# Where the running attention state is decayed and summed: a diagonal matmul on TensorE, or a multiply-add on VectorE

**Profile.** One profiled execution on the slowest core, in us unless ns is written; L12 is line 12 of the kernel. 1 busy time (PEld: TensorE's weight loads), 2 busy tenths in 40 slices (PEclk: granted clock), 3 DMA queues, 4 the chain that ended last, 5 costly groups with the idle time before them and its releaser, 6 DMA issues.

```text
span 716.8 us, 16281 instructions
## 1 busy us (share of the span) xinstructions
PE 669.3 (93%) x6415; PEld 641.5 (89%) x6415; DVE 450.9 (63%) x1098; ACT 203.1 (28%) x420; POOL 169.8 (24%) x185
## 2 busy tenths in 40 slices
PE   6889999745999999999999999999999999999995
PEld 5779989635899999999999999999999999999995
DVE  7736655786856876686768577756876683362230
ACT  5212224402312411331152115212411341152121
POOL 6957775403003101110111022002101131011001
PEclk9999998857999999999999999999999999999998
DMA  8987784105005001400410041005001314000000
GB/s 204 252 234 216 198 278 175 47 1 190 19 1 210 34 2 54 156 33 0 157 51 33 0 179 41 22 0 208 33 0 62 147 52 191 0 1 34 1 1 33
DMA packets 18049, 63.65 MB, mean 89 GB/s; under 512 B 3280, under 2 KB 7120, under 8 KB 15952
## 3 DMA queue, kind: packets, MB, share of 16 engines
q0 software_dynamic: 5376, 34.61, 13.1%
q1 hardware_dynamic: 9168, 23.61, 12.1%
q10 hardware_dynamic: 3456, 4.72, 1.9%
HBM read 53.49 MB, written 9.44 MB: 88 GB/s over the span
## 4 chain that ended last, share of the span: by engine, by line
PE 89%; DVE 6%; issue 2%; POOL 1%; DMA 1%; ACT 0%; POOLq 0%; SPq 0%; DVEq 0%
PE bank L1144 24%; PE bank L1146 23%; PE bank L1145 23%; PE bank L989 4%; PE bank L1013 3%; PE bank L1007 2%; PE bank L1049 1%; PE bank L1058 1%; PE bank L1108 1%; PE bank L1068 1%; PE bank L1032 1%; PE bank L1140 1%; PE bank L1036 1%; DVE above L733 1%; DVE above L728 1%
## 5 line engine op out<-in xcount | busy, mean ns | idle before, releaser
L414 POOL DMA_INDIRECT raw<-in_w,w_row x16 | 17.6, 1098 | 235.0 <-issue 129.8
L450 POOL DMA_INDIRECT out<-ot,idsc x24 | 26.8, 1115 | 190.5 <-ACT ot L585 188.0
L1144 PE MATMUL bank<-hh,w2h 128*128 128x384 f32 x192 | 66.6, 347 | 1.4 <-DVE w2l L961 1.4
L1144 PE MATMUL bank<-xh,w1h 128*128 128x384 f32 x192 | 67.8, 353 | 0.0
L1146 PE MATMUL bank<-xh,w1l 128*128 128x384 f32 x192 | 64.7, 337 | 0.0
L1146 PE MATMUL bank<-hh,w2l 128*128 128x384 f32 x192 | 64.5, 336 | 0.0
L1145 PE MATMUL bank<-xl,w1h 128*128 128x384 f32 x192 | 64.5, 336 | 0.0
L1145 PE MATMUL bank<-hl,w2h 128*128 128x384 f32 x192 | 64.4, 336 | 0.0
L894 DVE TENSOR_TENSOR hl<-tmp_c,hh 128x384 fp32r<-128x384 f32 x48 | 26.8, 558 | 56.9 <-ACT hh L570 56.9
L567 ACT ACTIVATE tmp_a<-bank 128x384 f32<-128x384 f32 x48 | 23.6, 492 | 130.2 <-PE bank L1146 130.2
L557 ACT ACTIVATE hh<-bank 128x384 fp32r<-128x384 f32 x64 | 31.5, 493 | 77.0 <-PE bank L1146 76.9
(11 more groups left out here) (182 smaller groups left out, 1714.4 us busy)
## 6 DMA issues: line engine op xcount, KB each, us to landing
rk<-in_rk SPq DMA_DIRECT2D x48, 192.0 KB, 3.7
kv<-in_kv SPq DMA_DIRECT2D x24, 384.0 KB, 5.1
x_rows<-ysb ACTq DMA_DIRECT2D x24, 192.0 KB, 3.5
given_m<-in_m SPq DMA_DIRECT2D x3, 1152.0 KB, 10.9
given_m<-in_m_out SPq DMA_DIRECT2D x1, 1152.0 KB, 16.1
out<-ot,idsc POOLq DMA_INDIRECT x24, 2.6
xg<-x_rows,idg POOLq DMA_INDIRECT x21, 3.1
raw<-in_w,w_row POOLq DMA_INDIRECT x16, 7.8
```

The lines of the kernel that those rows point to most:

```text
L414: g.indirect_dma_start(out=raw[i][:], out_offset=None, in_=(w1_d, w2_d)[i], in_offset=bass.IndirectOffsetOnAxis(ap=w_row[:, 0:1], axis=0), ...
L450: g.indirect_dma_start(out=out_d, out_offset=bass.IndirectOffsetOnAxis(ap=idsc[:, j:j + 1], axis=0), in_=ot[:, j, :], in_offset=None, boun ...
L1144: pe.matmul(out, wh_, ah, start=first, stop=False)
```

**Starting point.**

| what | value |
|---|---|
| time, median of 3 runs | 719.68 us (717.58 to 720.1) |
| the profiled execution: its own time, its span | 718.56 us, 716.8 us |
| TensorE busy, whole span | 669.3 us (93%) |
| 60 to 90 us, busy: PE, DVE, ACT, POOL | 30.00, 18.88, 8.33, 22.89 us |
| one unit in that stretch (L1032 starts at 88.07, next at 92.91 us) | 4.84 us |
| one unit without `grow` (L989 starts at 125.02, next at 129.13 us) | 4.11 us |
| in a unit of that stretch, DVE | L652 1.29, L617 1.22, L646 0.56 us |
| in a unit of that stretch, POOL | L388 0.99, L392 1.27, L398 1.56 us |
| granted TensorE clock, 90 to 120 us and 60 to 90 us | 0.89 and 1.00 of 2.4 GHz |

**Reference program.**

```python
B, H, S, D = 4, 8, 768, 48
for t in range(S):
    kt, vt, rt = k[:, :, t], v[:, :, t], r[:, :, t]
    cur = einsum('bhd,bhe->bhde', u * kt, vt)
    y[:, :, t] = einsum('bhd,bhde->bhe', rt, state + cur)
    state = w[None, :, :, None] * state + einsum('bhd,bhe->bhde', kt, vt)
# then, on the 3072 rows of y: each of 8 experts takes 384 rows, relu(x @ w1[e]) @ w2[e];
# max of three x @ w (relu), @ w_out
```

**Patch.** The state is kept in SBUF as float32, `state`, cleared by GpSimd at the start. `grow` only sums the chunk's own contribution, for every unit. VectorE, after the mask of the next unit, does four instructions of 128 x 48 per unit (20 units): state = state * w^128 + PSUM. ScalarE copies `blocks` from `state`. The left operand of `grow` is 64 columns wide where it was 48, so that the unused rows hold finite numbers. The eight ScalarE instructions that made `fade` go, as do 128 diagonal matmuls.

```diff
+        state = at("state", [ROWS, B, NP, D], F32, (place[0] + 63) // 64 * 64)
-        fade = sb("fade", [ROWS, NP, D])
+            g.memset(state[:], 0.0).then_inc(s_set, 1)
...
             def block_state(u, b):
-                    act.wait_ge(s_stps, u + 1)
+                    act.wait_ge(s_state, u + 1)
                     act.wait_ge(s_yps, u + 1)
-                    a.copy(blocks[rows, b, :, par, :],
-                           bank[rows, 4 + 2 * (b % 2), 0:NP * D].rearrange("p (n d) -> p n d", d=D)).then_inc(s_block, 1)
+                    a.copy(blocks[rows, b, :, par, :], state[rows, b, :, :]).then_inc(s_block, 1)
...
-                    a.activation(fade[rows_, n, :], ident[rows_, 64 * par:64 * par + D], ACT.Relu,
-                                 scale=powers[rows_, 7, 0, n:n + 1]).then_inc(s_fade, 1)
...
+            def update(u):
+                b = u % B
+                dve.wait_ge(s_stps, u + 1)
+                if u >= B:
+                    dve.wait_ge(s_block, 2 * (u - B) + 2)
+                for n in range(NP):
+                    ins = v.scalar_tensor_tensor(out=state[:, b, n, :], in0=state[:, b, n, :],
+                                                 scalar=powers[:, 7, 0, n:n + 1],
+                                                 in1=bank[:, 4 + 2 * (b % 2), n * D:(n + 1) * D],
+                                                 op0=ALU.mult, op1=ALU.add)
+                ins.then_inc(s_state, 1)
...
                 if n < NU:
                     mask(n)
+                if 1 <= n < NU - B + 1:
+                    update(n - 1)
...
             def grow(u):
                 if u >= 2:
-                    pe.wait_ge(s_block, u * 2 - 2)
+                    pe.wait_ge(s_state, u - 1)
...
-                if not first_chunk:
-                    for h in range(H):
-                        n, par = h // 2, h % 2
-                        pe.matmul(bank[64 * par:64 * par + D, where, n * D:(n + 1) * D], fade[:, n, :],
-                                  blocks[:, b, n, par, :], start=n == 0, stop=False, skip_group_check=True)
+                flat = kv[q][:].rearrange("p two h d -> p (two h d)")
                 for h in range(H):
                     n, par = h // 2, h % 2
-                    mm = pe.matmul(bank[64 * par:64 * par + D, where, n * D:(n + 1) * D], kv[q][:, 0, h, :], kv[q][:, 1, h, :],
-                                   start=first_chunk, stop=True, skip_group_check=True)
+                    mm = pe.matmul(bank[64 * par:64 * par + 64, where, n * D:(n + 1) * D], flat[:, h * D:h * D + 64],
+                                   kv[q][:, 1, h, :], start=True, stop=True, skip_group_check=True)
```

More of the change, by code:

```diff
@@ L261, in build @@
         s_stps = sem("state_summed")
-        s_fade = sem("fade_ready")
+        s_state = sem("state_updated")
         s_uw = sem("u_times_w_ready")
@@ L296, in build @@
         s_out = sem("out_stored")
-        N_SET = 18
+        N_SET = 19
         block = ctx.enter_context(nc.Block())
@@ L1021, in grow @@
                 b, q = u % B, u % Q
-                first_chunk = u < B
                 pe.wait_ge(s_knsc, u + 1)
                 if u >= 2:
-                    pe.wait_ge(s_block, u * 2 - 2)
+                    pe.wait_ge(s_state, u - 1)
                 where = 4 + 2 * (b % 2)
-                if u == B:
-                    pe.wait_ge(s_fade, 2 * NP)
-                if not first_chunk:
-                    for h in range(H):
-                        n, par = h // 2, h % 2
-                        pe.matmul(bank[64 * par:64 * par + D, where, n * D:(n + 1) * D], fade[:, n, :],
-                                  blocks[:, b, n, par, :], start=n == 0, stop=False, skip_group_check=True)
+                flat = kv[q][:].rearrange("p two h d -> p (two h d)")
                 for h in range(H):
                     n, par = h // 2, h % 2
-                    mm = pe.matmul(bank[64 * par:64 * par + D, where, n * D:(n + 1) * D], kv[q][:, 0, h, :], kv[q][:, 1, h, :],
-                                   start=first_chunk, stop=True, skip_group_check=True)
+                    mm = pe.matmul(bank[64 * par:64 * par + 64, where, n * D:(n + 1) * D], flat[:, h * D:h * D + 64],
+                                   kv[q][:, 1, h, :], start=True, stop=True, skip_group_check=True)
                 mm.then_inc(s_stps, 1)
```

**After the run.** The kernel now needs 0.76% less time.

The changed kernel takes 712.37 us (median of 20 runs, 709.33 to 721.2) against 718.13 us before (20 runs). The ratio is 0.9924, with a 95% interval of 0.9905 to 0.9943: 5.5 us less, between 4.1 and 6.8. Ratios and their intervals leave out slow executions, of which there were two among the 20 of the changed kernel. The profiled execution of the changed kernel took 710.49 us, with a span of 708.7 us; it is thus some 2 us under its median, and the two traces lie 8.1 us apart.

The account below looks back on a forecast made before the run. TensorE's full queue was taken to bound the attention: 7.8 us leave it and 2.6 us return, net 5.2 us less. With a little taken off the gain, the forecast was 714.9 us, range 711.3 to 718.3.

Parts of the forecast that it names:

- The pace: In the attention from 60 to 90 us, TensorE is busy 30.00 of 30.00 us and sets 4.84 us per unit.
- The bare saving: In TensorE's queue, the diagonal matmuls' 0.49 us leave each of 16 units, 7.8 us in all.
- this 0.49: In `grow`, the 16 sum instructions with 64 columns of weights were priced at 0.49 us, where they had taken 0.36.
- the queue's term: On TensorE, 7.8 us saved less 2.6 us given back by dearer sums: net 5.2 us less.
- The wider left operand: In the sums, loading 64 columns of weights instead of 48 gives back 0.13 us in 20 units, 2.6 us.
- VectorE's part: Four updates per unit take at most 0.2 us each, 0.8 us together, and hide; some 0.7 us stays idle.
- rightly said to fit: GpSimd works 3.82 us of a unit against a new period near 4.5 us, so it fits.
- the cleared state lies beside the start's path: At the kernel's start, clearing the state was said to lie off the path; no time was counted for it.
- The gaps in TensorE's stream and the clock after them: Gaps such as 1.60 us at 103 us, then half clock, may shift 2 or 3 us either way; counted as unchanged.

**Why the prediction was right, and which of its terms were not.**

The prediction was 714.9 us, 4.8 us less than the 719.68 us then known of the kernel before (the median of its three runs); measured were 712.37 against 718.13 us, 5.5 us less by the ratio. The main cause of the gain is the time that left TensorE's queue, 3.6 us of it net: in the steady stretch of the attention the matmuls that make the state's contribution (`grow`) fell from 0.85 to 0.60 us of a unit, and a unit from 4.84 to 4.58 us, in 16 units. TensorE is busy all of that stretch before and after, and everything later waits for it. With eight matmuls of the old size put back beside the new VectorE work, the ratio to the kernel before was 1.0023 (1.0000 to 1.0046), the gain gone. With the diagonal matmuls only deleted from the kernel before (which leaves the decayed state out of the result), it was 0.9900 (0.9862 to 0.9938), so the gain is there without any new work.

Point by point:

- The pace was rightly read: a TensorE that is busy 30.00 of 30.00 us, with units of equal length, gives back what is taken out of its queue.
- The bare saving was put too high. The prediction took the 0.49 us of the diagonal matmuls as gone and priced the 16 instructions of the sums that stay at 0.49 us with the wider operand, where they had taken 0.36: 0.36 us less a unit. They cost 0.60 us, so 0.25 less. The term that failed is this 0.49: 0.13 us of the old 0.49 belonged not to the diagonal matmuls but to whatever group comes first behind the scores. The scores use tiles of 64 rows and 128 columns of TensorE's array, the sums tiles of 128 rows and 48 or 64 columns. The wide sums took 0.47 us behind small matmuls of 128 rows and 48 columns, and 0.60 both behind the scores and behind a single matmul of 128 rows and 128 columns; the 48-column sums took 0.36 behind the diagonal matmuls and 0.49 behind the scores. So the queue's term was 16 x 0.25 - 4 x 0.11 = 3.6 us, not 5.2. The Trainium skill, page "TensorEngine Tiling (Array Packing)", section "Key Properties", states that changing the tiling mode drains the engine, and 0.13 us behind both other forms, with none between 48 and 64 columns, agrees with it.
- The wider left operand was priced right: 0.13 us a unit was expected, 0.11 measured, by 0.60 against 0.49 us with the operand at 48 columns again.
- VectorE's part was right: the four updates were put at 0.8 us at most and take 0.78; they hide. Doubled, they filled VectorE (30.00 of 30.00 us busy) and a unit stayed at 4.58 us, the kernel at 0.9932 (0.9907 to 0.9956) against 0.9924 without the doubling.
- GpSimd was rightly said to fit, though its work in a unit grew from 3.82 to 4.08 us (0.83 + 1.98 + 1.27), within a period of 4.58.
- That the cleared state lies beside the start's path was wrong. GpSimd's 0.73 us of clearing `state` come before its clearing of `blocks`, a VectorE copy beside them grew from 0.64 to 1.31 us, and the first scores started 0.66 us later (10.21 instead of 9.55 us; those of the fourth unit 0.87 us later). All six traces with the cleared state have them at 10.21 to 10.24 us, the three without at 9.54 to 9.55.
- The gaps in TensorE's stream and the clock after them were counted as unchanged, with 2 or 3 us either way. That was wrong for the pair of traces. There the attention ended 9.0 us earlier (its first routing step started at 130.52 instead of 139.54 us), and only 2.64 us of that arose in the 11 gapless units. Most of the rest came with smaller gaps and with a clock of 1.00 instead of 0.67 of 2.4 GHz from 102 to 112 us. The profiled execution was a lucky one, 2 us under its median.

The trace of the kernel before had shown the price of standing first. In its first units, which have no diagonal matmuls, the sums (L1036) come right behind the scores (L989) and take 0.49 us, not 0.36:

```profile
22.96 1.16 PE bank L989 x16
24.12 0.49 PE bank L1036 x16
```

So the predicted 4.8 us less came close to the measured 5.5 by errors that cancel: 1.6 us too much for the queue and nothing for the start's 0.7, against nothing for the gaps. That part was luck. The queue's 3.6 us, less 0.7 at the start, leave between 1 and 4 us of the gain (4.1 to 6.8 us) to other things, the gaps and the clock before all. Whether this comes from the smaller number of instructions is not settled. With one 96-column matmul a unit in place of the eight diagonal ones, at equal queue time and 224 instructions fewer, the kernel before took 0.9997 (0.9968 to 1.0025) of its time, which speaks against it. Two kernels with about 4.95 us a unit, one with 16 and one with 2 extra instructions in each, stood at 1.0023 and 0.9985, and one with 2 extra instructions and 5.14 us a unit at 1.0006 (0.9984 to 1.0028), level with the kernel before at its 4.84, which speaks for it. Where in a unit the gaps fall, and what the DMA engines do just then, was not isolated.

**What to carry to other kernels.**

When a group of matmuls is taken out of a full queue, look at what stood before it: the cost of changing the tile's form stays and lands on the next group, so price that group from a place where it already stands behind the same neighbour. Work at a kernel's start, such as clearing a new buffer, can sit on the path even where its engine has time to spare later. A whole engine's busy share is no measure of what it can still take; its idle time inside one period is, and short work put into a wait of that period costs nothing until the sum of its work reaches the period. A single pair of traces can overstate a change where rare gaps decide part of it, so read the gapless stretch for the change's own cost and the medians for the outcome.

**What the runs showed of the hardware.**

- Gaps of TensorE with no wait behind them stand a multiple of 256 instructions apart, and were 0.59 to 3.32 us long in the traces before and after, with a DMA share of about 1 in each of them. All nine traces of this case have one after instruction 961 and one after 4289.
- Late in the attention, after gaps of 1.60 us (kernel before), 1.55 us (the eight small matmuls put back) and 1.22 us (the operand at 48 columns again), the granted clock fell to the half level. After 0.79 and 0.74 us (kernel after) it stayed full, but so it did after 2.06 and 1.20 us (the kernel before with 224 instructions fewer), so the length of the gap alone does not decide it.
- VectorE's scaling, with both inputs in SBUF, holds GpSimd up; the updates, with one input in PSUM, do not. In the kernel after, the k product of GpSimd starts 0.18 us into the scaling, of which 1.12 us are left, and takes 1.98 us, where it took 0.99 before; the 0.83 us product beside the updates took 1.56 before, beside the scaling. The Trainium skill, page "SBUF — State Buffer", section "SBUF: two separate sides", states that a VectorE instruction with two SBUF inputs and a GpSimd instruction that reads SBUF exclude each other, so that the later one waits until the first has ended, and the trace agrees with it.
- One float32 matmul of 96 columns costs 0.39 us in this place and one of 216 columns 0.56: 1.4 ns a column and a fixed 0.25 us by these two points, while the eight small ones come to 0.06 us each (0.49 us for eight). The single ones also leave the next group its 0.13 us for the change of form.
